# First expert's two up products ahead of its three down products, and low parts of early queries on VectorE

**Trace summary.** One profiled execution on the slowest core, in us unless ns is written; L12 is line 12 of the kernel. 1 busy time (PEld: TensorE's weight loads), 2 busy tenths in 40 slices (PEclk: granted clock), 3 DMA queues, 4 the chain that ended last, 5 costly groups with the idle time before them and its releaser, 6 DMA issues. The chain is left out here.

```text
span 858.0 us, 12917 instructions
## 1 busy us (share of the span) xinstructions
PE 825.0 (96%) x4527; PEld 738.2 (86%) x4527; DVE 540.8 (63%) x1107; ACT 416.7 (49%) x795; POOL 217.5 (25%) x260
## 2 busy tenths in 40 slices
PE   5599999999999999999999999999999999999996
PEld 4589999898989999898989989789898788888885
DVE  2785675643378786438777644885555775797451
ACT  4685675632346363334645321352344455686540
POOL 7784423411143242214232100001000222111210
PEclk9899999999999999999999999999999999999998
DMA  4644453432244352214334221435621598984410
GB/s 162 204 146 157 140 184 101 150 120 85 74 136 150 120 197 74 99 55 151 127 111 159 76 74 49 124 123 165 252 100 38 169 389 307 378 304 145 142 37 27
DMA packets 51584, 124.42 MB, mean 145 GB/s; under 512 B 5207, under 2 KB 5223, under 8 KB 51376
## 3 DMA queue, kind: packets, MB, share of 16 engines
q1 hardware_dynamic: 47200, 112.90, 38.1%
q0 software_dynamic: 2576, 7.39, 2.4%
q10 hardware_dynamic: 1728, 3.15, 1.0%
HBM read 117.12 MB, written 7.08 MB: 145 GB/s over the span
## 5 line engine op out<-in xcount | busy, mean ns | idle before, releaser
L1609 PE MATMUL bank<-xTh,w1h 128*128 128x384 f32 (+2 forms) x544 | 180.6, 332 | 6.9 <-DVE xTl L1351 5.3
L1611 PE MATMUL bank<-xTh,w1l 128*128 128x384 f32 (+2 forms) x544 | 179.1, 329 | 0.0
L1610 PE MATMUL bank<-xTl,w1h 128*128 128x384 f32 (+2 forms) x544 | 179.0, 329 | 0.0
L1053 ACT ACTIVATE hTh<-bank 128x384 fp32r<-128x384 f32 (+2 forms) x136 | 64.2, 473 | 182.2 <-PE bank L1611 181.9
L1609 PE MATMUL bank<-w2h,hTh 128*128 128x512 f32 x384 | 152.6, 397 | 0.0
L1611 PE MATMUL bank<-w2h,hTl 128*128 128x512 f32 x384 | 150.5, 392 | 0.0
L1610 PE MATMUL bank<-w2l,hTh 128*128 128x512 f32 x384 | 150.0, 391 | 0.0
L1365 DVE SCALAR_TENSOR_TENSOR hTl<-bank,hTh 128x384 fp32r<-128x384 f32 (+2 forms) x136 | 71.9, 530 | 84.8 <-ACT hTh L1053 84.3
L1609 PEld LDWEIGHTS bank<-xTh,w1h 128*128 128x128 f32 x544 | 102.8, 189 | 8.5 <-DVE xTl L1351 5.9
L1610 PEld LDWEIGHTS bank<-xTl,w1h 128*128 128x128 f32 x544 | 102.8, 189 | 0.6
L1611 PEld LDWEIGHTS bank<-xTh,w1l 128*128 128x128 f32 x544 | 102.8, 189 | 0.0
(11 more groups left out here) (234 smaller groups left out, 1521.4 us busy)
## 6 DMA issues: line engine op xcount, KB each, us to landing
ring_a<-w1a SPq DMA_DIRECT2D x52, 512.0 KB, 3.7
ring_a<-w2a SPq DMA_DIRECT2D x52, 512.0 KB, 4.1
ring_b<-w1b SPq DMA_DIRECT2D x28, 512.0 KB, 7.7
raw_qk<-qk SPq DMA_DIRECT2D x48, 256.0 KB, 3.4
ring_b_more<-w2b SPq DMA_DIRECT2D x24, 512.0 KB, 5.9
ring_b<-w2b SPq DMA_DIRECT2D x12, 512.0 KB, 6.0
ring_b_more<-w1b SPq DMA_DIRECT2D x8, 512.0 KB, 6.2
raw_v<-v SPq DMA_DIRECT2D x12, 256.0 KB, 2.6
```

What stands on the lines that cost most here:

```text
L1053: eng.activation(hTh[:, f, cols], moe_bank[moe_no["up", u, f] % 3][:, 0:cols.stop - cols.start], ACT.Relu).then_inc(h_hi, 1)
L1609: eng.matmul(o, ah, bh, start=start, stop=False)
L1610: eng.matmul(o, ah, bl, start=False, stop=False)
L1611: return eng.matmul(o, al, bh, start=False, stop=stop)
```

**Timings so far.**

| what | value |
|---|---|
| median of three runs | 857.73 us |
| profiled execution, own time | 859.76 us |
| profiled execution, span in the trace | 858.0 us |
| TensorE matmuls (PE) busy | 825.0 us, 96% |
| VectorE (DVE) busy | 540.8 us, 63% |
| ScalarE (ACT) busy | 416.7 us, 49% |
| GpSimd (POOL) busy | 217.5 us, 25% |
| granted TensorE clock, mean | 0.993 of full |

**Task.**

```python
# attention: q, k, v are (2, 8 heads, 768, 64)
scores = q @ k.T / 8, kept where key < 4 or 0 <= query - key < 128
x = softmax(scores) @ v                          # reshaped to (1536, 512)
# first mixture: w1 (4, 512, 1024), w2 (4, 1024, 512)
p = domain_probs / domain_probs.sum(-1)
x1 = sum(p[:, e] * (relu(x @ w1[e]) @ w2[e]) for e in range(4))
# second mixture: w1 (8, 512, 1024), w2 (8, 1024, 512)
logits = normalized(x1) @ normalized(expert_emb).T / tau
e = argmax(logits)
out = softmax(logits)[e] * (relu(x1 @ w1[e]) @ w2[e])
```

**Modification.** For windows as narrow as this one the change does the following. The first expert's use of tile 0 makes only its up product; the down products of all three tiles follow the up product of tiles 1 and 2, and the split of the second weight matrix moves to that second up product. The low parts of the queries of the first twelve pairs, and of the keys of the first four, go from GpSimd to VectorE. Loaded queries and keys have three places in place of two. In the plan the weighing of pair 3 comes at the end of step 5, the gate preparation at step 0, the value splits of the first tiles and the first weight splits at other steps. In the routing the count comes ahead of part of the up products for the early expert, and the low copies and the first down products of that expert come behind the destinations. The scratch for software DMA is halved.

```diff
--- before
+++ after
...
     RING_B_FIRST = 12
-    RAWS = 2
+    RAWS = 3 if is_near(n_sink, window) else 2
     PIECE = F
...
     SB = 3 if near else 1
+    LOWS = PAIRS if near else 0
+    LOW_QS = 3*PAIRS if near else 0
     PB = 2 if near else 1
...
         for t in range(UNITS + 3):
-            done = max(t - 3, 0) // PAIRS
+            done = max(t - 3, t // 6 * PAIRS if t < 2 * PAIRS else 0, 0) // PAIRS
             if 1 <= t <= UNITS:
...
             yield ("tick", done)
+            if t >= 3 and t != PAIRS + 2:
+                yield from weigh(t - 3)
             if t >= 3:
-                yield from weigh(t - 3)
                 done = (t - 2) // PAIRS
...
                 yield ("split_qk", *divmod(t + 2, PAIRS), True, True)
-            if PAIRS < t < UNITS and t % PAIRS == 1:
-                yield ("split_v", t // PAIRS)
-            if t < UNITS and t % (NB * PAIRS) == PAIRS + 1:
+            if 2 * PAIRS < t < UNITS and t % PAIRS == 1 or t == 2:
+                yield ("split_v", max(t // PAIRS, 1))
+            if t < UNITS and t % (NB * PAIRS) == PAIRS + 2:
                 yield ("split_sinks", t // (NB * PAIRS))
+            if t == 0:
+                yield ("prepare",)
             if t == 2:
...
                 yield ("warm", t)
+            if t == PAIRS + 1:
+                yield from weigh(PAIRS - 1)
+                done = 1
             yield ("tick", done)
...
         last = u + 1 == len(uses)
+        joined = len(uses) > 1 and uses[1][:2] == uses[0][:2]
+        from_tile = 0 if joined and u == 1 else t0
+        w2_split_in = [1] + loads[1:] if joined else loads
         assert not new_next or tiles * FT >= 4 * W1P - 2
-        if u == 0:
+        if u == 0 and not near:
             yield ("prepare",)
...
             yield ("up", u, f, 1)
-            if u in loads and f % 2 == 0:
+            if u in w2_split_in and f % 2 == 0:
                 yield ("split_w", load_of[u], W1P + f // 2)
...
             yield ("tick",)
-        for t in tiles_of_use(u):
+        if joined and u == 0:
+            return
+        for v, t in [(v, t) for v in ((0, 1) if joined and u == 1 else (u,)) for t in tiles_of_use(v)]:
             for part in range(FT):
-                yield ("down", u, t, part)
+                yield ("down", v, t, part)
                 if last_of_chunk and t and part == 2:
...
                         yield ("ids_early",)
-                at = (t - t0) * FT + part
+                at = (t - from_tile) * FT + part
                 if fetches is not None and at in (5, 17):
...
                     yield ("up_b", 0, 1, k)
-                yield ("turn_hs_early", 0, 0)
-                for k in range(KT // 2):
-                    yield ("up_b", 1, 0, k)
             yield ("count",)
             if EARLY:
-                for k in range(KT // 2, KT):
+                yield ("turn_hs_early", 0, 0)
+                for k in range(KT):
                     yield ("up_b", 1, 0, k)
...
         t = k // 3
-        if near and k % 3 == 0 and 3 <= t < 3 + W1P:
-            plan.append(("split_w_lo", 0, t - 3))
-        if near and k % 3 == 2 and 2 <= t < 2 + W1P:
+        if near and k % 3 == 1 and 2 <= t < 2 + W1P:
             plan.append(("split_w", 0, t - 2))
+        if near and (k % 3 == 2 and 2 <= t < 1 + W1P or k % 3 == 1 and t == 1 + W1P):
+            plan.append(("split_w_lo", 0, t - 2))
     for k in range(0 if near else W1P):
...
                     heads = slice(2 * p, 2 * p + 2)
+                    if n < LOWS:
+                        continue
+                    if n == LOWS:
+                        once.wait_ge(k_lo, k_nth(n - 1))
+                    if n == LOW_QS and n:
+                        once.wait_ge(q_lo, q_nth(n - 1))
                     once.wait_ge(qk_hi, n + 1)
...
                         once.wait_ge(scaled, g * PAIRS + p)
-                    if use_q:
+                    if use_q and n >= LOW_QS:
                         low = q_hl[DH:P, heads, :]
...
                     once.wait_ge(upped, up_nth(u, f))
-                    once.wait_ge(downed, tiles_before[u])
+                    once.wait_ge(downed, tiles_before[loads[load_of[u]]])
                     eng.activation(hTh[:, f, cols], moe_bank[moe_no["up", u, f] % 3][:, 0:cols.stop - cols.start],
...
                     eng.reciprocal(rtau[:, :], tau_in[:, :]).then_inc(rtau_made, 1)
+                elif kind == "split_qk" and raw_no[step[1:]] < LOW_QS:
+                    _, g, p, _, _ = step
+                    n, heads = raw_no[step[1:]], slice(2 * p, 2 * p + 2)
+                    low = q_hl[DH:P, heads, :]
+                    once.wait_ge(qk_hi, n + 1)
+                    if n < LOWS:
+                        eng.tensor_tensor(k_l[:, heads, k_place(g)], raw_qk[:, n % RAWS, 1, :, :],
+                                          k_h[:, heads, k_place(g)].bitcast(F32), ALU.subtract).then_inc(k_lo, 1)
+                    eng.tensor_tensor(low, raw_qk[DH:P, n % RAWS, 0, :, :], low.bitcast(F32),
+                                      ALU.subtract).then_inc(q_lo, 1)
                 elif kind == "min":
...
             choose(T0 if EARLY else 0, G)
-            if EARLY:
-                copy_h_lo(eng, once, 0, 0)
-
             once.wait_ge(counted, 1)
...
             if EARLY:
-                copy_h_lo(eng, once, 0, 1)
+                copy_h_lo(eng, once, 0, 0)
             once.wait_ge(slotted, 2 if EARLY else 1)
...
             if EARLY:
+                copy_h_lo(eng, once, 0, 1)
                 copy_h_lo(eng, once, 1, 0)
...
-            if EARLY:
-                down_b(eng, once, 0, range(3))
             once.wait_ge(sending, 3)
...
             if EARLY:
-                down_b(eng, once, 0, range(3, FT // 2))
+                down_b(eng, once, 0, range(FT // 2))
                 turn_hs(eng, once, 1, 0)
...
     arrays = {n: np.ascontiguousarray(a) for n, a in arrays.items()}
-    nc = bacc.Bacc("TRN2", target_bir_lowering=False, num_devices=1, dynamic_dma_scratch_size=4096)
+    nc = bacc.Bacc("TRN2", target_bir_lowering=False, num_devices=1, dynamic_dma_scratch_size=2048)
     args = [nc.dram_tensor(n, a.shape, mybir.dt.from_np(a.dtype), kind="ExternalInput").ap() for n, a in arrays.items()]
...
```

**Effect.** About level: a run takes 0.22% more time than it did.

The changed kernel takes 859.36 us (median of 22 runs, 857.00 to 863.84) and the kernel before 857.41 us (22 runs, 855.01 to 860.32): ratio 1.0022, 95% interval 1.0013 to 1.0031. It is slower by 0.2%.

What follows compares the result with a forecast made beforehand. TensorE was taken to bound the kernel almost everywhere except the first forty microseconds, where GpSimd is busiest. A gain of 7 us, less 2 us of new waits, with routing at zero, gave 5 us: 852.8 us, range 847.0 to 858.5.

Steps and rivals of the forecast that it cites:

- the sum of 7 us for the start: First forty microseconds: shorter waits for low parts of queries (3) and of x (3), and faster clock (1), gain 7 us.
- Some 3 of the other 5.2: Waits for queries' low parts from GpSimd, 12.2 us, 7.0 before the first score: some 3 us of the rest come back.
- Some 3 of the 5.3: TensorE's 5.3 us wait for the low part of x before the first up product: some 3 us come back.
- Perhaps 1 us: 128-column matmul takes 0.41 to 0.48 us after the wait, 0.27 later: a shorter wait gives perhaps 1 us.
- 2 us back as new waits: Stage with attention of tiles 1 and 2 woven in gets denser without tile 0's down product: 2 us lost.
- The reordered routing at zero: Routing: products only move around the same chain, counted as zero, give or take 1 us.
- The forecast way to the other side: Denser stage: TensorE waits some 9 us more for scores and weights, ending at 860 us; chance of slower 0.09.

**Why the prediction was wrong.**

The forecast was 852.8 us, some 5 us less than before; the kernel got 1.95 us slower (857.41 to 859.36). The main cause of the loss is the new place of the first weight's four splits (a rounded copy of a piece of the first expert's weights by ScalarE, and what the rounding left by VectorE) in the order of these two engines. With that one piece put back and all the rest of the change kept, the kernel took 856.36 us in place of 859.36, 0.9980 of the kernel before in place of 1.0022, and its seventh pair's score started 3.6 us earlier (24.52 us for 28.13). In the changed kernel the high copies stood ahead of the query copies on ScalarE, and the low parts ahead of the scores' minimum on VectorE, in the steps that lead to the first up product.

The step that failed is the sum of 7 us for the start: the prediction took waits off the rows of before, named GpSimd as what bounds the first stage, and had no term for how long the next engine in line would take. The moved splits it put at nothing, without a reason, though the diff shows them; they cost 3.0 us. Its terms, one by one:

- "Some 3 of the other 5.2" for the queries' low parts: these waits went wholly (12.2 to 6.0 us, all that is left being ahead of the first score), and the fourth score came 3.55 us earlier. But ahead of the first up product 3.7 us of waits for the scores' minimum came in their place, where there were none before, and by the seventh score the lead was -0.4 us. The move itself did carry a gain: with all low parts back on GpSimd the seventh score came 2.9 us later than in the changed kernel. That kernel took 860.09 us, only 0.7 more than the changed one, but at a median granted clock of 0.997 against 0.9925.
- "Some 3 of the 5.3" before the first up product: it measured 2.7 us (5.29 to 2.59), near the forecast. But of the 3.9 us by which that product starts earlier only 0.3 us are left at a down product some 204 us into the trace.
- "Perhaps 1 us" from the clock: it went the other way in the traces. Before, one stretch of half clock (1.2 GHz) from 33.4 to 40.2 us held 3.58 us of busy TensorE; after, two stretches, 23.6 to 27.0 and 33.8 to 37.2 us, hold 2.75 and 3.40. The matmul at 14.32 us, from which the term was read in part, lies in a stretch whose row gives the granted clock as 1.00. Extra transposes that nothing reads, put into TensorE's gaps, took 2.4 us off the changed kernel and 2.4 us off the kernel before, so the clock takes the same toll of both and is not the main cause of the difference; at a granted clock of 0.993 to 0.995 the changed kernel took 858.59 us (10 runs) and the kernel before 857.11 (27 runs).
- "2 us back as new waits" in the stage behind the first up product, made denser by joining the down products: the size was right. Idle time behind waits there (up to 100 us) went from 1.87 us to 4.33 us. But the price is not shown to be one of joining: with the joined down products taken apart the kernel took 860.74 us, not less.
- The reordered routing at zero: with it put back the kernel took 858.57 us, 1.0009 of before (0.9988 to 1.0029), which tells it neither from zero nor from the whole loss.
- The forecast way to the other side, 9 us more of waits in the dense stage, did not come about (2.5 us); the loss went away by an edit to the stage that the prediction took for the gain.

What stays open: the splits explain 3.0 of the some 7 us between the forecast difference and the measured one. With them put back, the waits ahead of the first up product were 7.0 us fewer than before (19.2 to 12.2) and those behind it 2.6 us more, much as forecast, and its trace ran 3.8 us ahead of the kernel before at 250 us; yet by the medians it gained only 0.8 us. The trace of before is of an execution 2.35 us above its median, and one trace of each doesn't show where typical executions differ. Likewise, in the changed kernel's trace idle time of TensorE in the first 100 us fell by 2.0 us (21.0 to 19.1), of which longer busy work at half clock takes back some 1.3 us by estimate, and the medians differ by 1.95 us against it. The low parts on VectorE and the splits in their old place were not tried apart from each other with the rest as before, nor were the splits on ScalarE and on VectorE.

**What to carry to other kernels.**

Taking work off the engine that a stage waits for is worth only what the next engine in the chain leaves: list, for one step, what stands ahead of the critical operation in each engine's own order, and price every moved filler there, not only the operation that was the point of the change. A filler (here a weight split with slack) belongs behind the operation that the next step waits for, or where that operation's input is not there yet: with the weight copy behind the query copy, and the split begun before the query copy had arrived, the kernel took 856.36 us, and 859.36 with both ahead. When two medians come from different granted clocks, compare runs at like clocks too. And an earlier start of a product is not a gain until a later point, at which both kernels have done the same work, comes earlier too.

**What the runs showed of the hardware.**

VectorE and GpSimd held each other up. In the changed kernel, timeline of VectorE and GpSimd:

```profile
28.84 2.03 DVE L1387 TENSOR_TENSOR w1l<-ring_a,w1h 128x1024 fp32r<-128x1024 f32 x1
...
28.75 1.04 POOL L888 TENSOR_TENSOR s_sb<-s_sb,expsum 128x512 f32<-128x512 f32 x1 [2.31 <-DVE expsum L1373]
29.75 1.71 POOL L857 TENSOR_TENSOR k_l<-raw_qk,qk_h 128x256 fp32r<-128x256 f32 x1
```

The split, 1.23 us at its shortest in this stage, took 2.03 us when it began 0.09 us behind a scaling of scores on GpSimd; that ended at 29.79 us, and the split 1.08 us after it. The low part of a key, 0.72 us at its shortest in this stage, began at 29.75, took 1.71 us and ended 0.6 us after the split. The Trainium skill ("SBUF — State Buffer", section "Who interferes with whom") says that these two engines alone share a port pair and that it is locked whole, not divided; this trace agrees: each operation lasts about as long as the rest of the other's and its own time one after the other (0.95 and 1.23 us, for 2.03 measured; 1.12 and 0.72 us, for 1.71).

Half clock came after two gaps with work between: in the changed kernel TensorE was idle for 1.11 us before 18.39 us and for 2.24 us before 22.21 us, and from 23.6 to 27.0 us the granted clock was 0.50, so 1.2 GHz. With unread transposes in such gaps it was 1.00 from 16 to 60 us, and the kernel, with TensorE busy for 96% of its span, took 0.3% less (859.36 to 856.93 us).
